# Zero fill of the slot buffer in fourteen equal parts, x stored ahead of the last pair's loads, and unread matrix products in the tensor engine's waits

### What does this kernel compute?

```python
# 1. attention: q, k, v (4, 8, 576, 64); a query block of 64 sees the key blocks up to its own
scores = np.where(block_i >= block_j, scale * q @ k.T, -1e9)
attn = exp(scores - max) / (sum + 1e-9);  x = (attn @ v) as (2304, 512)
# 2. mixture of experts, 8 experts, 512 -> 1024 -> 512, for tokens with x @ w_skip > 0
e_idx = np.argmax(x @ w_gate, axis=1);  gate_w = softmax(x @ w_gate)[e_idx]
out = x;  out[chosen] = x + gate_w * (np.maximum(x @ w1[e], 0) @ w2[e])
# 3. dense, 512 -> 2048 -> 512, for all tokens
h = out @ w_in
g = np.maximum(h, 0) + alpha * np.minimum(h, 0)
return g @ w_out
```

### What was edited?

The fill of `y_slots` was made of four parts of three tiles, one of five and one of eleven, the last of them behind the last pair's loads and ahead of twelve of the stores of x. Now there are fourteen parts of two tiles, one beside each of the pairs 1 to 14. The stores of x for tiles 5 to 11 and the first three tails now stand ahead of the wait for the last pair and of its loads. Further, the tensor engine computes products that nothing reads: two at the start, three before the ranks, four behind them, four behind the first token numbers, ten behind the experts, and two, two and three of half width behind the dense part's first transposes. VectorE clears a piece of `x_tok` at the start for the first of these.

```diff
-        REST_TILES, UNLOADED_TILES = 3, 5
-        LAST_TILES = SLOT_TILES - REST_TILES * (PAIRS - 4 - 2 * KD) - UNLOADED_TILES
+        ZERO_TILES = SLOT_TILES // (PAIRS - 2)
...
-            def zero_tiles(at, count):
...
+            def zero_tiles(n):
+                dst = y_slots.rearrange("(t p) d -> p t d", p=P)[:, bass.ds((n - 1) * ZERO_TILES, ZERO_TILES), :]
+                sp.dma_start(dst, zeros[:].unsqueeze(1).to_broadcast([P, ZERO_TILES, D])).then_inc(y_zeroed, 16)
...
             def weights_step(m, e, odd):
...
+                zero_tiles(m + KD * e)
             def rest_step(n, odd, more):
                 load_step(n, odd, more)
-                zero_tiles((n - 2 * KD - 1) * REST_TILES, REST_TILES if more else UNLOADED_TILES)
+                zero_tiles(n)
                 save_tile(n - 2 * KD - 1)
...
             load_step(PAIRS - 2, 0, False)
-            sp.wait_ge(pv_done, 2 * (PAIRS - 1))
-            load_v(PAIRS - 1)
-            zero_tiles(SLOT_TILES - LAST_TILES, LAST_TILES)
-            sp.dma_start(alpha_sb[:], ...).then_inc(alpha_loaded, 16)
+            zero_tiles(PAIRS - 2)
             for t in range(PAIRS - 2 * KD - 3, (B - 1) * FULL):
                 save_tile(t)
             for b in range(B - 1):
                 save_tail(b, 0, D)
+            sp.wait_ge(pv_done, 2 * (PAIRS - 1))
+            load_v(PAIRS - 1)
+            sp.dma_start(alpha_sb[:], ...).then_inc(alpha_loaded, 16)
             save_last(0, D - P)
             save_last(D - P, D)
...
         def _(pe):
+            def stay_busy(t, count, cols=D, rows=zeros[:], square=ident[:]):
+                for _ in range(count):
+                    pe.matmul(t[:, 0:cols], square, rows[:, 0:cols], start=True, stop=True)
...
+            pe.wait_ge(filled, 1)
+            stay_busy(bank[1], 2, D, x_tok[:, 0, :], x_tok[:, 0, 0:P])
             pe.wait_ge(ident_0, 11)
...
+            pe.wait_ge(zeros_set, 1)
+            stay_busy(bank[2], 3)
             pe.wait_ge(member_ready, 1)
...
             last.then_inc(ranks_done, 1)
+            stay_busy(bank[2], 4)
...
             last.then_inc(tokens_done, 1)
+            stay_busy(bank[2], 4)
             pe.wait_ge(picks_ready, len(PIECES) + 1)
...
                     last.then_inc(u_tr, 1)
+                    stay_busy(bank[3], 2 if i < CH - 1 else 3, D // 2)
...
+            stay_busy(bank[3], 10)
             first_transposes()
...
+            dve.memset(x_tok[:, 0, :], 0.0).then_inc(filled, 1)
             dve.memset(sum_eps[:], 1.0).then_inc(ones_ready, 1)
```

More of the change, by code:

```diff
@@ L287, in program @@
         ident_0 = sem("ident_0")
+        filled = sem("filled")
         ones_ready = sem("ones_ready")
@@ L384, in program @@
         W2Q = KF // KD
-        REST_TILES, UNLOADED_TILES = 3, 5
-        LAST_TILES = SLOT_TILES - REST_TILES * (PAIRS - 4 - 2 * KD) - UNLOADED_TILES
+        ZERO_TILES = SLOT_TILES // (PAIRS - 2)
+        assert ZERO_TILES * (PAIRS - 2) == SLOT_TILES
         SAVED = 16 * ((B - 1) * FULL + B - 1 + 4)
@@ L512, in _ @@
             load_step(PAIRS - 2, 0, False)
-            sp.wait_ge(pv_done, 2 * (PAIRS - 1))
-            load_v(PAIRS - 1)
-            zero_tiles(SLOT_TILES - LAST_TILES, LAST_TILES)
-            sp.dma_start(alpha_sb[:], alpha.rearrange("(t p) -> p t", p=P), allow_slow_non_contiguous=True).then_inc(alpha_loaded, 16)
+            zero_tiles(PAIRS - 2)
             for t in range(PAIRS - 2 * KD - 3, (B - 1) * FULL):
@@ L520, in _ @@
                 save_tail(b, 0, D)
+            sp.wait_ge(pv_done, 2 * (PAIRS - 1))
+            load_v(PAIRS - 1)
+            sp.dma_start(alpha_sb[:], alpha.rearrange("(t p) -> p t", p=P), allow_slow_non_contiguous=True).then_inc(alpha_loaded, 16)
             save_last(0, D - P)
@@ L533, in _ @@
             sp.wait_ge(routed, 1)
-            sp.wait_ge(y_zeroed, 16 * (PAIRS - 2 - 2 * KD))
+            sp.wait_ge(y_zeroed, 16 * (PAIRS - 2))
             with sp.Fori(0, E // 2 - 1) as e2:
```

### What does the profiler show before the change?

How to read it: one execution, slowest core, us unless ns; L and a number is a source line. 1 busy time by engine, 2 the same in 40 slices (tenths; PEclk the granted TensorE clock), 3 DMA queues, 4 the chain that set the end, 5 groups by cost and what they waited for, 6 DMA issues and landing times.

```text
span 819.7 us, 16022 instructions
## 1 busy us (share of the span) xinstructions
PE 762.3 (93%) x5887; PEld 667.5 (81%) x5888; DVE 432.3 (53%) x818; ACT 246.9 (30%) x617; POOL 207.0 (25%) x227
## 2 busy tenths in 40 slices
PE   5999999984599999999499999999999999999997
PEld 4677777763589999998399999999999989999996
DVE  3788888878444442255556544344434444434442
ACT  4666666654033331333111121121121112112111
POOL 6555555520212430041488510010010001000000
PEclk9999999997699999999699999999999999999999
DMA  6476665529186761395332120020020002001001
GB/s 131 127 189 179 184 182 162 164 72 301 58 305 234 252 229 55 116 330 220 91 103 78 26 77 0 0 77 0 0 47 30 0 0 77 0 0 39 1 0 40
DMA packets 89336, 85.54 MB, mean 104 GB/s; under 512 B 62928, under 2 KB 64080, under 8 KB 88784
## 3 DMA queue, kind: packets, MB, share of 16 engines
q1 hardware_dynamic: 80640, 57.02, 22.9%
q0 software_dynamic: 4208, 14.95, 6.3%
q10 hardware_dynamic: 4448, 13.01, 4.5%
HBM read 64.78 MB, written 20.19 MB: 104 GB/s over the span
## 4 chain that ended last, share of the span: by engine, by line
PE 83%; DVE 7%; DMA 4%; issue 2%; SPq 2%; DVEq 1%; ACT 1%; POOL 0%; ACTq 0%; POOLq 0%
PE bank L994 25%; PE bank L1005 24%; PE bank L942 10%; PE bank L956 8%; PE bank L810 5%; PE bank L735 4%; DVE p_t L1280 2%; PE bank L769 2%; PE bank L775 2%; DMA w_sb<-in_moe_w_dram 1%; DVE neg_max L1260 1%; PE bank L819 1%; DVE neg_max L1257 1%; PE bank L980 1%; PE bank L929 1%
## 5 line engine op out<-in xcount | busy, mean ns | idle before, releaser
L1568 DVE TENSOR_SCALAR g_sb<-bank,alpha_sb 128x384 f32<-128x384 f32 x96 | 59.3, 618 | 211.4 <-PE bank L994 211.4
L1215 ACT CAST g_hi<-g_sb 128x384 fp32r<-128x384 f32 x96 | 49.4, 515 | 320.0 <-DVE g_sb L1570 320.0
L994 PE MATMUL bank<-u_hi,wi_hi 128*128 128x384 f32 x384 | 130.1, 339 | 1.4 <-DVE u_lo L1541 1.4
L994 PE MATMUL bank<-u_hi,wi_lo 128*128 128x384 f32 x384 | 130.0, 339 | 0.0
L994 PE MATMUL bank<-u_lo,wi_hi 128*128 128x384 f32 x384 | 129.5, 337 | 0.0
L1005 PE MATMUL bank<-wo_lo,g_hi 128*128 128x512 f32 x285 | 112.6, 395 | 0.0
L1005 PE MATMUL bank<-wo_hi,g_lo 128*128 128x512 f32 x285 | 112.3, 394 | 0.0
L1005 PE MATMUL bank<-wo_hi,g_hi 128*128 128x512 f32 x285 | 111.6, 392 | 0.0
L942 PEld LDWEIGHTS bank<-rows_t,w_sb 128*128 128x128 f32 x832 | 97.6, 196 | 2.6 <-DVE rows_t L1483 1.5
L942 PE MATMUL bank<-rows_t,w_sb 128*128 128x128 f32 x832 | 97.8, 280 | 1.1 <-DVE rows_t L1483 1.1
L1101 ACT ACTIVATE p_sb<-bank,neg_max 128x128 f32<-128x128 f32 (+2 forms) x144 | 78.2, 553 | 58.2 <-DVE neg_max L1260 33.5
(11 more groups left out here) (196 smaller groups left out, 1169.5 us busy)
## 6 DMA issues: line engine op xcount, KB each, us to landing
w_sb<-in_moe_w_dram ACTq DMA_DIRECT2D x6, 2048.0 KB, 8.5
w_sb<-in_moe_w_dram SPq DMA_DIRECT2D x6, 2048.0 KB, 10.0
w_sb<-in_moe_w_dram SPq DMA_DIRECT2D x16, 512.0 KB, 4.3
v_nat<-in_v_dram SPq DMA_DIRECT2D x32, 128.0 KB, 2.4
y_out<-in_moe_w_out_dram POOLq DMA_DIRECT2D x16, 256.0 KB, 2.9
out_dram<-y_out SPq DMA_DIRECT2D x16, 256.0 KB, 2.7
qk_nat<-in_q_dram SPq DMA_DIRECT2D x30, 128.0 KB, 2.5
qk_nat<-in_k_dram SPq DMA_DIRECT2D x30, 128.0 KB, 2.5
```

Source lines behind the costliest of these rows:

```text
L994: last = pe.matmul(dst, w[:, j, P * f:P * f + P], u[:, j, :], start=z == 0, stop=z == len(terms) - 1)
L1215: act.copy(g_hi[:, f % GB, :], g_sb[:, f % 2, :]).then_inc(g_hi_done, 1)
L1568: dve.tensor_scalar(g, a, 0.0, alpha_sb[:, f:f + 1], ALU.min, ALU.mult).then_inc(neg_done, 1)
```

### What were the times without the change?

| | |
|---|---|
| time, median of 3 | 823.77 us (818.78 to 825.74) |
| the profiled execution | 821.57 us, its span 819.7 us |
| PE busy | 762.3 us, 93% of the span |
| DVE busy | 432.3 us, 53% |
| ACT busy | 246.9 us, 30% |
| POOL busy | 207.0 us, 25% |
| chain that ended last | PE 83%, DVE 7%, DMA 4%, issue 2%, SyncE's queue 2% |
| moved by DMA | 85.54 MB, mean 104 GB/s |

### What was predicted before the run?

Two hand-overs, attention to experts and experts to dense part, bound it, TensorE nearly idle at 0.50 clock; 3.8 + 3.0 + 0.5 + 0.9 + 0.3 = 8.5 us, so 823.8 - 8.5 = 815.3 us, range 809.5 to 820.5.

### Faster or slower?

Faster: a run takes 1.4% less time than it did.

| | before | after |
|---|---|---|
| time, median | 824.75 us (818.78 to 826.88, 4 runs) | 811.61 us (810.92 to 814.88, 4 runs) |
| ratio | | 0.9864, 95% interval 0.9831 to 0.9897 |
| the profiled execution, its span | 821.57 us, 819.7 us | 812.04 us, 810.2 us |
| PE busy | 762.3 us, 93% | 779.6 us, 96% |
| chain that ended last | PE 83%, DVE 7%, DMA 4% | PE 84%, DVE 9%, DMA 1% |

What follows compares the result with a forecast made beforehand.

Steps and rivals of the forecast that it cites:

- Step 1: Hand-over from attention to experts: stores of x land near 202, so the gather starts near 203.85, 3.8 us less.
- Step 2: First expert tile: unread products in routing hold the clock; first layer 7.2 us, not 10.17, 3.0 less; transposes 0.5 less.
- Step 3: Experts to dense part: first block waits for the last input-weight subtraction, so a warm engine saves only 0.9 us.
- Two small terms: The start gives perhaps 0.3 us; fills among the weight loads use free DMA time and count for nothing.
- The bad case: Unread products at half speed last twice as long, delay ranks about 2 us, second numbers about 3; time about 826 us.

### Why was the prediction right, and where its terms were off?

The forecast was 815.3 us, in a range of 809.5 to 820.5: 8.5 us less than before, 7.3 of it in the hand-over from attention to the experts. Measured were 811.61 us, a ratio of 0.9864. The direction, the range and the place were right. In the two profiles the gain is 9.5 us, 7.07 of it in that hand-over, which comes near the forecast; the terms behind it were less right than their sum, as the steps below show.

**The main cause.** The fill of eleven tiles stood in SyncE's queue ahead of the stores of x, and the first gather of rows had to wait for these. With the fill in fourteen small parts and the stores moved ahead, but without any unread products, the time fell from 822.67 to 817.23 us (ratio 0.9936), and the stage between attention and the experts' second layer from 33.23 to 27.46 us. The whole change took this stage to 26.16. With the fill in small parts, the unread products in, and the stores put back in their old place, it was 25.88 us. So splitting the fill carries 5.8 of the 7.1 us there.

**Step 1, the gather starts 3.8 us sooner: the wait right, the number partly luck.** It went from 207.68 to 203.76 us, 3.9 sooner, and what it waits for last turned from a store into the token numbers. But 0.7 us of this is an attention that ended sooner in that profile; counted from its end, the gather came 3.2 us sooner. The prediction let the gather start 0.3 us behind the token numbers; it started 0.91 us behind them, in all five kernels where it waits for them. The two errors cancel. Only half of the reason was needed, too. The prediction set both the smaller fill and the earlier stores into the sum; with the stores put back behind the last pair's loads the gather still started at 203.72 and the kernel took 812.13 us. With the fill split, the order of the stores is worth nothing; whether the order alone would have done it, no run shows.

**A term that was missing, 1.1 us.** The first rows reached TensorE 5.0 us sooner, not 3.9, since the gather's own issue on GpSimd fell from 2.53 to 1.09 us. Before, it began at 207.68, in the middle of a subtraction of two SBUF tensors on VectorE (206.97 to 209.26), and ended 0.95 us behind that, about the time such an issue takes elsewhere (0.95 to 1.09). With the unread products alone it was the same: 2.75 us, ending 0.95 us behind the subtraction. With only this subtraction moved out of the way in the kernel before, the issue took 1.09 us and the first layer's first product came 1.3 us sooner after the gather's start. The early gather slips in ahead of the subtraction. The Trainium skill, page "SBUF — State Buffer", section "SBUF: two separate sides", says that VectorE and GpSimd share a pair of ports as an exclusive lock, which whoever starts first keeps for the whole instruction, also where the VectorE instruction has two SBUF inputs and the GpSimd one reads SBUF. The two long issues agree with that, if the issue of a gather counts as such an instruction.

**Step 2, the held clock is worth 3.0 us in the first layer and 0.5 in the transposes: the mechanism right, the shares off.** The first layer fell by 2.76 us, from 10.17 to 7.41. But it took 8.89 us with the fill and stores alone, so 1.3 of this came without any unread product. With the unread products alone it took 9.55 us: TensorE waited 4.5 us for rows, and the granted clock was down to 0.66 over 210 to 220. On top of the early gather the unread products in routing brought 1.3 us of this stage, and without it 0.35. The transposes did shrink from 1.09 to 0.63 us, but the copy behind them did not start before VectorE had written the second token numbers, and the lead at the first product was the same 5.0 us as at the transposes. The Trainium skill, page "TensorE: Matmul & The Clock Gate", section "What's actually happening", says of the clock that "the default state is throttled, and activity releases the throttle"; the two traces agree, with 0.50 granted over 198 to 204 us in the nearly idle routing of before and 1.00 where products of zeros that nothing reads fill it.

**Step 3, a warm engine saves only 0.9 us at the dense part, because it waits for the last subtraction of the input weights: this step failed.** Without the ten and the seven unread products there, the dense part's twelfth product, the first that needs this subtraction, came 2.4 us later behind the experts' end, and over eight profiles the dense stage took 428.1 us with and 430.3 without them. Of the 2.4 us, 0.9 are there at the first product already, ahead of which the transposes run and no such subtraction is waited for; 1.5 come in the eleven products behind it. The prediction took the subtraction's 3.08 us from the profile as its price. It is 2.28 us; before, GpSimd had begun a rounding of weights 0.10 us ahead of it and held it up. In the changed kernel VectorE starts first, GpSimd's rounding takes 2.86 in place of 1.03 us, and TensorE waits about 0.2 us. All eight profiles agree: in the three where GpSimd began first (1.03 or 1.04 us), VectorE's subtraction took 2.58 to 3.08 us and ended 2.14 or 2.15 us behind GpSimd's; in the five where VectorE began first (2.28 us), GpSimd's took 2.79 to 3.17 us and ended 0.89 or 0.90 us behind VectorE's.

**Given back, about 1.2 us.** The changed kernel led by 408.95 - 398.28 = 10.7 us at that twelfth product and by 9.5 at the end. About 0.3 us went between it and the first product with the output weights (4.40 us before, 4.71 after). The chain of waits of the changed kernel shows where another 0.6 went:

```profile
429.94 0.16 DVE u_sb L1566
430.10 1.54 issue
431.65 3.71 DVE u_sb L1566 x2
435.36 0.54 DVE g_sb L1580
```

These are three additions on VectorE, which read two SBUF tensors each, beside GpSimd's splitting of the output weights. They took 5.42 us in a row here; one takes 0.75 us where GpSimd is not at work. Before, the three took 3.89:

```profile
441.01 3.89 DVE L1554 SCALAR_TENSOR_TENSOR u_sb<-u_sb,gate,x_tok 128x512 f32<-128x512 f32 x3
```

TensorE's next projection then waited 0.63 us for its operand in the changed kernel, and before it did not wait. That the additions met more of GpSimd's work is read from the rows, and no run tests it.

**Two small terms.** The prediction gave the two unread products at the start 0.3 us. Without them the changed kernel took 813.11 us, which is inside the scatter, so this stays open. It counted nothing for the fills beside the weight loads, and nothing is seen: in the middle of attention, pair followed pair in the 10.9 us of before.

**The bad case came about in part, and cost nothing.** It had the unread products last twice as long at half speed and hold up the ranks and the second token numbers. In the changed kernel's profile the clock was full when they began, at 191.56 us, and each group ended before what follows was ready. But in profiles of four of the five kernels that have them the granted clock fell to 0.50 for some microseconds between 201 and 208 us, and the last group in routing took about 5.4 us and not 3.68. The ranks were not touched. The products behind that group, for the second token numbers, came about 1.1 us later, in the kernel with the stores put back, yet these numbers did not, since VectorE was busy with a subtraction until 208.5 us either way: the stage from attention to the second layer took 25.88 to 26.17 us in all four kernels with an early gather and these products.

### What carries over to other kernels?

A large transfer that nobody waits for should not stand in a queue ahead of small ones that somebody does; split it into parts where the DMA engines have room, and look afterwards which of the moves was needed. Unread products kept TensorE's clock here only as far as the next wait of some 4.5 us, and not in every execution up to there, so shorten the wait first and fill what is left. Measure a gain from the mark where the stage begins: two profiles of like kernels differ by a microsecond before it. And when a VectorE or GpSimd instruction takes longer in a profile than its like elsewhere, look what the other of the two was doing as it began, before its time is taken as a price.

### What did the runs show of the hardware?

The kernel before scatters more than the changed one: its 27 runs beside these experiments took 817.59 to 827.42 us, while the changed kernel and the three that leave out or move back one part of it took 810.92 to 814.88 in 16 runs. Of 19 of its runs the four slowest were granted a mean clock of 0.966 to 0.969 and the two fastest 0.974, though one of 824.09 us had 0.974 too; the changed kernel's four had 0.992 to 0.995. Besides the two hand-overs the clock dipped at other places from profile to profile: over 177 to 184 us it was 0.78 in the kernel before and in the changed one without the unread products at the start, and 1.00 in the changed kernel. That may be part of why the runs differ by more than the two profiles do; how much, no run here separates.

Of a subtraction or addition on VectorE that reads two SBUF tensors and an instruction on GpSimd that reads SBUF, the one that began second ended a fixed time behind the first in all eight profiles: 0.89 or 0.90 us for GpSimd's 128x512 rounding, which takes 1.03 us alone, and 2.14 or 2.15 us for VectorE's 128x2048 subtraction, which takes 2.28. The profile shows no wait for it, only the longer instruction.
